# Moving one ScalarE cast of weight sums behind the first tile of units of the next pair

### What is the reference?

```python
def _moe2_ref(x, U, V, w_ch1, w_ch2):      # x: 2 x 768 x 512, w_ch1: 512 x 2048, w_ch2: 2048 x 512
    h = x.transpose(0, 2, 1) @ U @ V
    u = x + h.transpose(0, 2, 1)
    ch = np.maximum(u @ w_ch1, 0.0) @ w_ch2
    return (u + ch).astype(np.float32)
```

### What does the change do?

In step g = 0 ScalarE no longer casts the weight sums of pair 2 (`combined_weights_hi(2)`), and VectorE no longer makes their low halves (`combined_weights_lo(2)`). In step g = 1 ScalarE casts them right behind `hidden_out(2, 0)`, and VectorE makes their low halves behind the first unit difference `combined_first(2)`, which now stands ahead of the weight differences of pair 3. Other steps keep their order. The amounts of work are the same.

```diff
@@ ScalarE, the loop over g
                 else:
                     hidden_out(g + 1, 0)
+                    if g == 1:
+                        combined_weights_hi(2)
                     if makes:
                         weights_hi(g + 2)
                     hidden_out(g + 1, 1)
                     hidden_hi(g + 1)
-                    if g == 0:
-                        combined_hi(1)
-                    if makes:
+                    if makes and g:
                         combined_weights_hi(g + 2)
-                    if g:
-                        combined_hi(g + 1)
+                    combined_hi(g + 1)
@@ VectorE, the loop over g
                     combined_lo(1)
                     weights_combined(2)
                     weights_lo(2)
-                    combined_weights_lo(2)
                 elif not last_of_part(g):
+                    if g == 1:
+                        combined_first(2)
+                        combined_weights_lo(2)
                     if makes:
                         weights_combined(g + 2)
-                    combined_first(g + 1)
+                    if g > 1:
+                        combined_first(g + 1)
                     if makes:
                         weights_lo(g + 2)
                     combined_others(g + 1)
```

### What does the profiler show before the change?

The page is one execution under the profiler, slowest core; times in us unless marked ns, Lnnn a source line. Parts: engine busy times, 40 slices in busy tenths (PEclk is TensorE's granted clock), DMA queues, the critical chain, the costliest instruction groups (busy, mean ns, idle before and its releaser), DMA issues.

```text
span 438.7 us, 9439 instructions
## 1 busy us (share of the span) xinstructions
PE 423.8 (97%) x3464; PEld 367.5 (84%) x3464; DVE 325.3 (74%) x863; ACT 253.1 (58%) x561; POOL 131.0 (30%) x212
## 2 busy tenths in 40 slices
PE   3999999999999999999999899999999999999996
PEld 2677777887887787776999799999999999999995
DVE  4799999455632643537179999979999979999966
ACT  3798898142455364566457566654666653756651
POOL 1677878921682175595500000000000000000000
PEclk9999999999999999999999999999999999999999
DMA  7878992110011001120021212120322220421102
GB/s 229 244 231 257 240 258 85 52 48 1 1 50 49 1 2 48 50 96 1 13 85 49 96 51 94 51 96 1 131 91 70 61 84 1 145 91 55 48 1 96
DMA packets 32210, 36.81 MB, mean 84 GB/s; under 512 B 9028, under 2 KB 21060, under 8 KB 32164
## 3 DMA queue, kind: packets, MB, share of 16 engines
q1 hardware_dynamic: 31730, 35.68, 26.3%
q10 hardware_dynamic: 434, 0.52, 0.4%
HBM read 33.05 MB, written 3.15 MB: 83 GB/s over the span
## 4 chain that ended last, share of the span: by engine, by line
PE 86%; DVE 7%; ACT 2%; issue 2%; DMA 2%; POOL 0%; ACTq 0%; DVEq 0%
PE ps_o L1507 29%; PE ps_s L1507 17%; PE ps_t L1507 8%; PE ps_t L1539 5%; PE ps_s L1526 5%; PE ps_o L1559 5%; PE ps_s L1743 5%; PE ps_o L1779 5%; PE ps_t L1759 4%; DMA qT<-in_q 2%; PE ps_o L1683 1%; ACT b_parts L942 1%; DVE b_parts L1402 1%; ACT hraw L927 1%; DVE t_mem L1391 0%
## 5 line engine op out<-in xcount | busy, mean ns | idle before, releaser
L739 ACT ACTIVATE prob<-prob,smin 128x256 f32<-128x256 f32 (+3 forms) x144 | 77.7, 541 | 35.5 <-DVE smin L1035 34.8
L927 ACT ACTIVATE hraw<-ps_o 128x512 f32<-128x512 f32 x48 | 28.7, 599 | 67.3 <-PE ps_o L1507 67.3
L661 POOL TENSOR_SCALAR prob<-prob,sinv,one 128x256 f32<-128x256 f32 (+1 forms) x96 | 50.9, 545 | 23.6 <-DVE sinv L1066 23.4
L708 POOL TENSOR_SCALAR prob<-prob,sinv,gate 128x128 f32<-128x128 f32 (+5 forms) x48 | 34.1, 721 | 57.5 <-DVE sinv L1086 55.9
L1507 PE MATMUL ps_o<-xh,w_late 128*128 128x512 f32 (+1 forms) x160 | 43.3, 334 | 0.0
L1035 DVE CUSTOM_DVE_ANT_0 prob<-ps_s,causal 128x128 f32<-128x128 f32 (+5 forms) x48 | 29.2, 615 | 18.3 <-PE ps_s L1743 11.5
L1035 DVE CUSTOM_DVE_ANT_0 prob<-ps_s,bias 128x256 f32<-128x256 f32 (+1 forms) x96 | 34.4, 398 | 8.1 <-PE ps_s L1526 7.7
L811 ACT ACTIVATE probT<-ps_t 128x512 f32<-128x512 f32 (+1 forms) x48 | 24.2, 539 | 20.1 <-PE ps_t L1759 20.0
L942 ACT ACTIVATE b_parts<-t_mem 128x1024 fp32r<-128x1024 f32 x27 | 28.4, 1052 | 7.5 <-DVE t_mem L1391 7.4
L1526 PE MATMUL ps_s<-kT,qT 64*128 64x256 f32 (+1 forms) x192 | 28.5, 423 | 3.8 <-DMA qT<-in_q 2.1
L1507 PEld LDWEIGHTS ps_o<-xh,w_late 128*128 128x128 f32 x160 | 27.8, 188 | 2.3
(11 more groups left out here) (274 smaller groups left out, 1284.0 us busy)
## 6 DMA issues: line engine op xcount, KB each, us to landing
fraw<-in_w SPq DMA_DIRECT2D x22, 512.0 KB, 3.5
wraw<-in_w SPq DMA_DIRECT2D x8, 512.0 KB, 3.3
kT<-in_k SPq DMA_DIRECT2D x16, 224.0 KB, 3.8
vN<-in_v SPq DMA_DIRECT2D x8, 384.0 KB, 4.3
out<-sums SPq DMA_DIRECT2D x12, 256.0 KB, 2.3
qT<-in_q SPq DMA_DIRECT2D x7, 384.0 KB, 3.2
vB<-in_v SPq DMA_DIRECT2D x8, 192.0 KB, 4.5
kT<-in_k SPq DMA_DIRECT2D x7, 128.0 KB, 3.7
```

What stands on the lines that cost most here:

```text
L661: pool.tensor_scalar(x, x, sinv[:, s:s + 1], one[:, 0:1], ALU.mult, ALU.mult).then_inc(norm_done, 1)
L708: pool.tensor_scalar(x, x, sinv[:, col + par:col + par + 1], gate[:, NT * b + i, e:e + 1], ALU.mult, ALU.mult).then_inc(mnorm_done, 1)
L739: act.activation(prob_s, prob_s, ACT.Exp, bias=smin[:, col:col + 1], scale=-1.0, accum_out=ssum[:, col:col + 1]).then_inc(done, 1)
L927: act.activation(hraw[:, 2 * f:2 * f + 2, :], ps_o[:, 0:TOKENS].rearrange("p (s n) -> p s n", s=2), ACT.Relu).then_inc(relu_done, 1)
```

### What were the times without the change?

| what | value |
|---|---|
| times of three executions | 441.77, 440.72, 438.24 us (median 440.72) |
| profiled execution, its own time | 440.47 us |
| span in the profile | 438.7 us |
| TensorE matmul (PE) busy | 423.8 us, 97% |
| VectorE (DVE) busy | 325.3 us, 74% |
| ScalarE (ACT) busy | 253.1 us, 58% |
| GpSimd (POOL) busy | 131.0 us, 30% |
| mean granted clock of TensorE | 0.999 |
| chain that ended last, share of PE / DVE / ACT | 86% / 7% / 2% |

### Did it help?

About level: a run takes 0.38% less time than it did.

| | before | after |
|---|---|---|
| time, median of 22 executions each | 440.67 us (437.27 to 443.12) | 438.65 us (437.99 to 440.19) |
| ratio, 95% interval | | 0.9962 (0.9945 to 0.9978) |
| a second comparison, medians of 29 and 12 executions | 439.64 us | 440.08 us; ratio 0.9988 (0.9961 to 1.0015) |
| span of the first profiled execution | 438.7 us | 437.1 us |

The changed kernel is a little faster by the first comparison, 0.4%. By the second it is 0.1%, with an interval that holds no change too; there its median is even 0.44 us above that of before (the ratio is an estimate from all executions and not the quotient of the medians). Predicted was 0.26%.

A forecast was written before the change was run, and what follows sets the result against it. TensorE was taken to set the time in the kernel's last part; of its 2.1 us hole 1.15 us was to be kept after a new wait for VectorE: 440.72 - 1.15 = 439.6 us, range 438.0 to 441.1 us.

The forecast's parts named there:

- The whole hole of 2.1 us goes: At the start of the weight products, the relu put ahead of the cast removes TensorE's hole: 248.26 - 246.15 = 2.1 us.
- VectorE isn't faster, and TensorE waits for the low halves of the third pair's units: At the third pair's first product, TensorE, 2.1 us earlier at 252.55, waits until about 253.5 us for VectorE's low halves.
- VectorE's moved difference is worth 0.35 us: The units' first difference (0.42 us, about 0.35 with overlap) moves ahead; low halves end at about 253.4, not 253.75 us.
- 1.15 us are kept and reach the end: From the third pair's first product: 254.65 - 253.5 = 1.15 us kept, reaching the end since VectorE has slack behind it.
- The way to a slower kernel: VectorE's chain to the units' low halves delayed, say 2 us, giving about 441.5 us; chance of over 1% slower 0.02.

### Why was the prediction right?

The forecast was 439.6 us, 1.15 us (0.26%) below before, within 1%. The time came to 438.65 us, within the range of 438.0 to 441.1 us, at a ratio of 0.9962 (0.9945 to 0.9978), and of 0.9988 (0.9961 to 1.0015) when it was timed again. The first two medians are 2.02 us apart, and the traces account for 0.7 to 0.9 us of that. The rest is not explained; the executions of one kernel spread over 2 to 6 us, and that the number lies in so wide a range is no proof of the mechanism. The proof is in the traces.

**The main cause** is ScalarE's order. In the kernel before, the ReLU of a finished tile of units stood behind a cast that waited for VectorE, and TensorE idled 1.96 us for it (2.1 us from start to start). With the ReLU ahead the wait is gone from the list of waits. With ScalarE's part of the change alone the hole was gone too; with VectorE's part alone it was there with 1.98 us. The ratios were 0.9968 (0.9945 to 0.9991) and 1.0003 (0.9975 to 1.0030). What the changed kernel keeps of the hole is what VectorE allows: 1.1 us at the next product of weights, 0.7 to 0.9 us at the end.

- **The whole hole of 2.1 us goes**: right. Units start 0.11 us behind the product ahead of them, which makes 2.12 us.
- **VectorE isn't faster, and TensorE waits for the low halves of the third pair's units**: right. The wait was forecast to end at 253.5 us on the clock of the trace before; it ended at 252.80 + 0.77 = 253.57 us, and was 1.12, 1.08 and 1.09 us long in three traces. (The prediction calls the differences that VectorE starts at 248.99 us those of the third pair; they are those of the fourth pair's weights. The sum doesn't change by it, and they started at 249.00 us on the same clock.) That it is this and no other wait was shown by placing the low halves of the fourth pair's weights behind them, 0.87 us of work: the wait fell to 0.27 us, and the lead over the kernel before had grown by 1.8 us just behind the product that waited, instead of by 0.9 to 1.0.
- **VectorE's moved difference is worth 0.35 us**: right, 0.34 us in the rows, and with ScalarE's part alone the wait was 1.42 us, 0.3 longer.
- **1.15 us are kept and reach the end**: kept, but not to the end. At the first product of the third pair each of the three traces of the changed kernel has kept 1.1 us, and at the end 0.87, 0.76 and 0.69 us. That the rest of the way takes nothing back was reasoned from VectorE's slack alone. VectorE did have it, as no new wait is listed; but 0.2 to 0.4 us were lost in steps that differ from trace to trace, where matmuls start 0.118 instead of 0.114 us apart. With ScalarE's part alone this took more, and 0.08 us were left at the end of its one trace.
- **Nothing was forecast for the clock**: this term was left out. One trace of before showed full clock up to its last microseconds, but a second one, and that with VectorE's part alone, had a fall to 1.2 GHz behind the hole that cost 1.5 us. The mean clock was at most 0.997 in 48 of 75 executions of before and in 10 of 35 of the changed kernel. If each such execution lost 1.5 us, 0.64 - 0.29 = 0.35 fewer of them would give 0.5 us, an estimate. The times speak for less: the executions of before with a low clock were on average only 0.4 us longer than the others, give or take 0.6 us. With the hole filled by extra matmuls whose product is zero the low clocks went to 5 of 24, but the ratios were 1.0005 (0.9985 to 1.0026) and 0.9991 (0.9966 to 1.0016). So the share of the falls in the measured gain is not shown, and may be nothing.

The way to a slower kernel (the new order delays VectorE's chain to the units' low halves) didn't come up: the chain got shorter, by 0.34 us from the fourth pair's first weight difference to the start of the third pair's low halves.

### What carries over to other kernels?

Put the operation that frees a buffer for the bottleneck engine ahead of one that itself waits for another engine. Here that cost nothing, since the cast waited for VectorE in either place and started at 246.57 us both times. What is gained is no more than the slack at the next thing that the bottleneck meets, the time by which it was ready before it was asked for: here the low halves were ready at 253.57 us and asked for at 254.65 us, so 1.1 us of a hole of 2.1 us could be kept. Follow the bottleneck, moved earlier, to its next semaphore, and see in the timeline when that is given. And where an effect is under half a per cent, read the lead between two traces at the same instructions rather than the medians, after taking a second trace of each kernel.

### What did the runs show of the hardware?

- **A hole of 2 us can be followed by a fall of TensorE's clock.** In two traces with a hole of 1.97 and 1.98 us the clock went to 1.2 GHz 1 to 1.5 us after TensorE had started again, with a granted clock of 0.57 from 248 to 252 us, at a cost of 1.5 us; in the first trace of before, with a hole of 1.96 us, it did not. With the hole filled by matmuls a low mean clock (at most 0.997) was in 5 of 24 executions instead of 48 of 75; with waits of 1.42, 1.1 and 0.27 us in its place it was in 5 of 10, 10 of 35 and 2 of 10. The Trainium skill, TensorE: Matmul & The Clock Gate, section "What's actually happening", says that the chip watches how busy the engine is in a window that runs freely and isn't started anew with the kernel; the traces agree in that the same program fell once behind a hole of 1.97 us and once, behind one of 1.96 us, not.
- **The opening of one program differs by microseconds between executions.** At 23 us the three traces of the changed kernel are 0.58, 2.55 and -1.04 us ahead of the first trace of before. Over all eleven traces the lead there spreads over 4.1 us, and the times of these executions over 4.2 us. Part of it is TensorE's wait for the load of `q`: it was 0.18 us in one trace and 2.61 us in another.
- **The pace of matmuls without waits has two levels at full clock.** Here is TensorE's timeline of the changed kernel and then of the one with ScalarE's part alone, at the same products:

```profile
255.98 0.39 PE L1509 MATMUL ps_s<-b_parts,a_third 128*128 128x256 f32 x2
256.20 0.28 PE L1509 MATMUL ps_s<-b_parts,a_third_low 128*128 128x256 f32 x1
256.32 0.39 PE L1509 MATMUL ps_o<-b_parts,a_third 128*128 128x256 f32 x2
256.54 0.28 PE L1509 MATMUL ps_o<-b_parts,a_third_low 128*128 128x256 f32 x1
256.66 0.39 PE L1509 MATMUL ps_o<-b_parts,a_third 128*128 128x256 f32 x2
```

```profile
255.51 0.40 PE L1506 MATMUL ps_s<-b_parts,a_third 128*128 128x256 f32 x2
255.75 0.28 PE L1506 MATMUL ps_s<-b_parts,a_third_low 128*128 128x256 f32 x1
255.86 0.40 PE L1506 MATMUL ps_o<-b_parts,a_third 128*128 128x256 f32 x2
256.10 0.28 PE L1506 MATMUL ps_o<-b_parts,a_third_low 128*128 128x256 f32 x1
256.22 0.40 PE L1506 MATMUL ps_o<-b_parts,a_third 128*128 128x256 f32 x2
```

Six matmuls take 256.66 - 255.98 = 0.68 us in one and 256.22 - 255.51 = 0.71 us in the other, and the granted clock from 256 to 260 us is 1.00 in both. With ScalarE's part alone the slower stretches went on to about 277 us and took back 0.5 of the 0.6 us gained. What sets the level wasn't tried.
